# One comparison for the query and key masks of a head, with the complement taken in ScalarE's copy

### What does this kernel compute?

```python
q_assign = np.argmax(np.einsum('bhsd,hcd->bhsc', q_n, c_n), axis=-1)
k_assign = np.argmax(np.einsum('bhsd,hcd->bhsc', k_n, c_n), axis=-1)
mask = q_assign[:, :, :, None] == k_assign[:, :, None, :]
scores = scale * np.matmul(q, k.transpose(0, 1, 3, 2))
scores = np.where(mask, scores, -1000000000.0)
scores = scores - np.max(scores, axis=-1, keepdims=True)
attn = np.exp(scores)
attn = attn / (np.sum(attn, axis=-1, keepdims=True) + 1e-09)
x = np.matmul(attn, v)            # then turned to 1536 tokens x 512
...
h = x @ w_in                      # 512 -> 2048, piecewise curve
x = curve(h) @ w_out              # 2048 -> 512
...
xn = x / rms * rms_g              # second block, 512 -> 1536 -> 512
out = (silu(xn @ w_gate) * (xn @ w_val)) @ w_out2
```

### What does the change do?

The two comparisons of 96 elements per partition (not equal for the queries, equal for the keys) become one comparison by equality of 192 elements, which raises the semaphore by 2. The query columns thus hold the opposite of what they held. ScalarE's copy to stage becomes Identity with a scale and a bias per partition, from a new tile flip: -1 and 2^50 in partitions 0 to 15 (queries), 1 and 0 in partitions 16 to 31 (keys). Four memsets on VectorE fill flip at the start, the last two behind a wait for the first two. Head 0 keeps its two comparisons and its copy.

```diff
--- before.py
+++ after.py
@@ -139,6 +139,8 @@
         m1 = place("m1", [P, 2 * NT], F32, C0, 1472)
         m2 = place("m2", [P, 2 * NT], F32, C0, 1536)
         dsum = place("dsum", [P, 8], F32, C0, 1600)
+
+        flip = place("flip", [2 * NC, 2], F32, C0, 1632)
 
         aat = [A0]
 
@@ -220,6 +222,7 @@
         mask_made = sem("mask_made")
         mask_transposed = sem("mask_transposed")
         mask_staged = sem("mask_staged")
+        flips_made = sem("flips_made")
         scores_done = sem("scores_done")
         scores_cut = sem("scores_cut")
         probs_done = sem("probs_done")
@@ -1238,8 +1241,11 @@
                     if not on(fixed, "msk"):
                         return
                     act.wait_ge(mask_transposed, n + 3)
+                    if fixed == -1:
+                        act.wait_ge(flips_made, 2)
                     assembled()
-                    act.activation(two(stage[:, :]), ps_o[0:2 * NC, :, 0:HALF], ACT.Copy)\
+                    act.activation(two(stage[:, :]), ps_o[0:2 * NC, :, 0:HALF], ACT.Identity,
+                                   bias=flip[:, 1:2], scale=flip[:, 0:1])\
                        .then_inc(mask_staged, 1)
 
                 def first_t(i):
@@ -1739,6 +1745,12 @@
             for r, x in ((0, -float(D) ** -0.5), (1, 1.0)):
                 dve.memset(fold[r * D:(r + 1) * D, :], x)
             dve.memset(half[:, :], 0.5)
+            dve.memset(flip[:, 0:1], 1.0)
+            dve.memset(flip[:, 1:2], 0.0).then_inc(flips_made, 1)
+            dve.wait_ge(flips_made, 1)
+            for r in range(0, 2 * NC, 2 * NC):
+                dve.memset(flip[r:r + NC, 0:1], -1.0)
+                dve.memset(flip[r:r + NC, 1:2], FAR_ROOT).then_inc(flips_made, 1)
             for c in range(NC):
                 dve.memset(ramp[:, c:c + 1], float(NC - c))
             dve.memset(minn[:, :, :], 0.0).then_inc(constants_made, 1)
@@ -1812,8 +1824,14 @@
                     else:
                         dve.wait_ge(first_masks_cleared, 1)
                     first = m2[:, :].rearrange("p (t s) -> p t s", s=2)
+                    if fixed != -2:
+                        dve.tensor_tensor(mskin[:, :, :].rearrange("p t (s c) -> p (t s) c", s=2),
+                                          ramp[:, :].unsqueeze(1).to_broadcast([P, 2 * NT, NC]),
+                                          m2[:, :].unsqueeze(2).to_broadcast([P, 2 * NT, NC]),
+                                          ALU.is_equal).then_inc(mask_made, 2)
+                        return
                     for s, same in ((0, ALU.not_equal), (1, ALU.is_equal)):
-                        dve.tensor_tensor(masks0[:, s, :, D:D + NC] if fixed == -2 else mskin[:, :, s * NC:(s + 1) * NC],
+                        dve.tensor_tensor(masks0[:, s, :, D:D + NC],
                                           ramp[:, :].unsqueeze(1).to_broadcast([P, NT, NC]),
                                           first[:, :, s:s + 1].to_broadcast([P, NT, NC]),
                                           same).then_inc(mask_made, 1)
```

### What did one profiled run look like?

How to read it: one execution, slowest core, us unless ns; L and a number is a source line. 1 busy time by engine, 2 the same in 40 slices (tenths; PEclk the granted TensorE clock), 3 DMA queues, 4 the chain that set the end, 5 groups by cost and what they waited for, 6 DMA issues and landing times.

```text
span 807.6 us, 15425 instructions
## 1 busy us (share of the span) xinstructions
PE 796.6 (99%) x5378; PEld 732.1 (91%) x5378; DVE 644.8 (80%) x1224; ACT 489.3 (61%) x897; POOL 405.7 (50%) x362
## 2 busy tenths in 40 slices
PE   8999999999999999999999999999999999999998
PEld 7999999999988988998998999888999999999997
DVE  7999999999988886666666679997777887878666
ACT  4888888889987876655655678777432222222221
POOL 3143443165578855635444356954394763919000
PEclk9999999999999999999999999999999999999999
DMA  6774484474441102100200200110210202101102
GB/s 159 171 176 112 105 192 110 107 175 116 102 110 46 37 2 59 47 1 27 79 1 27 79 1 28 57 49 2 58 35 1 79 1 57 36 27 27 41 34 84
DMA packets 64995, 53.65 MB, mean 66 GB/s; under 512 B 30016, under 2 KB 52544, under 8 KB 64928
## 3 DMA queue, kind: packets, MB, share of 16 engines
q1 hardware_dynamic: 63824, 52.15, 24.8%
q10 hardware_dynamic: 1104, 0.62, 0.3%
HBM read 27.30 MB, written 3.15 MB: 38 GB/s over the span
## 4 chain that ended last, share of the span: by engine, by line
PE 89%; DVE 6%; ACT 2%; issue 2%; DVEq 0%; ACTq 0%
PE ps L932 33%; PE ps L960 14%; PE ps L974 12%; PE ps L758 8%; PE ps L741 8%; PE ps L708 5%; PE ps L711 4%; PE ps L804 1%; PE ps L805 1%; DVE gl L1988 1%; PE ps L781 1%; PE ps L675 1%; PE ps L827 1%; PE ps L725 1%; DVE xr L2007 0%
## 5 line engine op out<-in xcount | busy, mean ns | idle before, releaser
L932 PE MATMUL ps<-th,wh 128*128 128x256 f32 x840 | 238.9, 284 | 2.3 <-DVE pair L1919 1.7
L932 PE MATMUL ps<-tl,wh 128*128 128x256 f32 x840 | 237.7, 283 | 0.0
L932 PE MATMUL ps<-th,wl 128*128 128x256 f32 x840 | 237.7, 283 | 0.0
L932 PEld LDWEIGHTS ps<-th,wh 128*128 128x128 f32 x840 | 161.0, 192 | 5.8 <-DVE pair L1919 2.3
L932 PEld LDWEIGHTS ps<-tl,wh 128*128 128x128 f32 x840 | 161.0, 192 | 2.0
L932 PEld LDWEIGHTS ps<-th,wl 128*128 128x128 f32 x840 | 161.0, 192 | 0.0
L2489 POOL TENSOR_TENSOR wl<-wraw,wh 128x448 fp32r<-128x448 f32 x80 | 102.6, 1307 | 1.3
L1782 DVE TENSOR_SCALAR_CACHE_REDUCE sf<-ps 128x768 f32<-128x768 f32 x96 | 91.4, 954 | 12.8 <-PE ps L711 10.3
L1791 DVE TENSOR_TENSOR ptl<-ps,pth 128x512 fp32r<-128x512 f32 x144 | 94.9, 683 | 5.1 <-ACT pth L1181 4.8
L1181 ACT ACTIVATE pth<-ps 128x512 fp32r<-128x512 f32 x144 | 82.6, 588 | 23.3 <-PE ps L758 17.2
L1191 ACT ACTIVATE pbuf<-sf,minn 128x768 f32<-128x768 f32 x96 | 89.0, 928 | 2.9 <-DVE sf L1782 1.4
(11 more groups left out here) (157 smaller groups left out, 1788.2 us busy)
## 6 DMA issues: line engine op xcount, KB each, us to landing
k<-atile SPq DMA_DIRECT2D x30, 192.0 KB, 3.2
q<-atile SPq DMA_DIRECT2D x28, 192.0 KB, 3.3
o1raw<-in_moe_w_out SPq DMA_DIRECT2D x8, 512.0 KB, 3.8
vnat<-in_v SPq DMA_DIRECT2D x16, 192.0 KB, 3.2
wraw<-in_moe_w_in SPq DMA_DIRECT2D x24, 128.0 KB, 2.4
moved<-osb SPq DMA_DIRECT2D x16, 192.0 KB, 4.2
wraw<-in_moe_w_val SPq DMA_DIRECT2D x24, 128.0 KB, 2.5
o2raw<-in_moe_w_out SPq DMA_DIRECT2D x12, 256.0 KB, 2.9
```

What stands on the lines that cost most here:

```text
L932: last = pe.matmul(dst[:, 0:HC], a[w][:, j, kt, :], b[c][:, j, kt, :], start=(opened and kt == 0 and i == 0), stop=(kt == KH - 1 and i == ...
```

### How long did it take before?

| | before |
|---|---|
| median of 3 runs | 808.62 us |
| profiled execution | 809.41 us, span 807.6 us |
| TensorE (matmul / weight load) busy | 796.6 / 732.1 us (99% / 91%) |
| VectorE busy | 644.8 us (80%) |
| ScalarE busy | 489.3 us (61%) |
| GpSimd busy | 405.7 us (50%) |
| granted clock of TensorE | full in all slices |

### What did the forecast say?

The attention stage was taken as bound by TensorE and VectorE almost in step, VectorE's time only partly paid by the end. About half of 3 us saved, added costs hidden: 808.6 - 1.5, about 807.2 us; range 804.8 to 809.8 us.

### Faster or slower?

The edit hardly moved the run time (+0.29%).

The kernel after took 810.70 us (median of 22 runs, 809.35 to 812.90), the kernel before 807.84 us (22 runs beside them, 805.79 to 811.74): a ratio of 1.0029, 95% interval 1.0019 to 1.0038. It is slower by about 2.3 us. The profiled execution took 810.45 us, its span is 808.6 us.

A forecast was written before the change was run, and what follows sets the result against it.

The forecast's parts named there:

- TensorE and VectorE run almost in step, half of the saving reaches the end: Attention stage: TensorE has little room to come forward, so perhaps half of VectorE's saving reaches the end, about 1.5 us.
- The saving on VectorE: One of two comparisons of a head removed: 0.1 to 0.4 us a head, about 3 us over 14 or 15 heads.
- The copy costs at most 0.07 us a head, 1 us in all: ScalarE's copy to stage, given scale and bias per partition: at most 0.07 us a head longer, 1 us in all.
- The masks go on by a transfer for a head two blocks later: Attention stage, after ScalarE's copy: a transfer takes the masks on for a head two blocks later; no size given.
- The memsets are hidden: Kernel start: four memsets and their wait cost some 0.3 us on VectorE, which later idles 1.55 us, so should be hidden.
- The strongest way to the other side: Attention stage: ScalarE's slower copy delays cut and transposes 0.07 to 0.15 us a head: about 810.5 us; chance of slower 0.06.
- VectorE's wait inside the comparison: Attention stage: part of the two comparisons' 0.76 us a head is waiting, which one instruction may meet as well.

### Why was the prediction wrong?

The prediction was 807.2 us, a small gain inside half a per cent; measured was 810.70 us against 807.84, a ratio of 1.0029.

**The main cause.** The change costs in two places, and the larger loss is far from the attention stage. The smaller: ScalarE's copy of the turned masks reads a scale and a bias per partition and takes 0.985 us in place of 0.802 us; TensorE's product of probabilities and values writes the same PSUM tile and waits for the copy's end, so each of five odd blocks of the attention stage is 0.17 us longer, 0.9 us in all. The larger: in the second feed-forward block VectorE and GpSimd meet at 505 us, and if GpSimd starts first, VectorE's instruction there takes 1.60 us instead of 0.70 (in the changed kernel 1.40), and the kernel some 2 us more. The times of the unchanged kernel lie at two levels for it, about 807.5 and 810.3 us. It was at the lower one in 14 of its 22 runs here, the changed one in none of 22; that is 1.77 us of the 2.41 us between the means. With GpSimd made to wait at that place the unchanged kernel took 807.67 us and the changed one 808.75 us. Why the change makes GpSimd always the first there is shown in part only (under the memsets).

**"TensorE and VectorE run almost in step, half of the saving reaches the end."** The saving on VectorE was sized well, 1.9 us over eight heads for 0.1 to 0.4 us a head. But VectorE turned it into 1.0 us more waiting for scores. With the one comparison alone the attention stage became 0.1 us shorter (209.1 us from the first head's masks to the last one's, against 209.2), not 1.5.

**"The copy costs at most 0.07 us a head, 1 us in all."** This term was mis-sized. It was the difference of two other copies' times, 0.88 us with one operand per partition and 0.81 us with none; the new copy has two. With one operand the copy of the masks took 0.893 us, with two 0.985: 0.09 us each, 0.18 us a head.

**"The masks go on by a transfer for a head two blocks later", so the copy has time.** This is the step that failed in kind. Who needs the copy's result was asked, but not who needs the place that it reads. TensorE's next product writes the tile that the copy reads, and in the odd blocks it started 0.15 us after the copy's end both before and after, so there was no room. With four of TensorE's transposes moved ahead of the product, the changed kernel's first to last turning of masks took 209.3 us instead of 210.1, but the unchanged kernel took 208.9 us with the same move, so 0.4 us stayed.

**"The memsets are hidden."** They are, for what they do: with the memsets alone the masks were turned from 18.3 to 227.5 us, to 0.1 us as before. Yet that kernel took 810.42 us, and the unchanged one beside it 808.02 us. What the prediction put at nothing is that a few instructions more or fewer on VectorE (four memsets more, fifteen comparisons fewer) shift other work far behind them. An 8 KB fetch of instructions moves against the load of the tenth block of weights, for which GpSimd waits before it meets VectorE. In all eight traces with the fetch beside that load its two transfers of w_val took 2.6 to 2.9 us to land, in all nine others 2.3 to 2.5 us, and VectorE went first, where no wait was added, only in two of the eight. Where the fetch was put back to its old place by idle memsets, 11 of 36 runs came out at the lower level; where it was elsewhere, 4 of 82. That the fetch delays the load, which delays GpSimd, which lets VectorE go first, fits all this. It is not fully shown: the runs compared came from different chips, the unchanged kernel's own share went from 4 of 26 to 14 of 22 between sets, and with the fetch ahead of the load GpSimd's start still differed by 0.5 us between traces.

**The strongest way to the other side** was said to be ScalarE's copy, at 810.5 us, 0.07 to 0.15 us a head, by delaying the rounding and the exponentials. The engine was right and so nearly was the time (810.70 us), but the second is luck: the copy costs by another wait, TensorE's for the tile, and 0.9 us only; the rest is the meeting at 505 us. The range ended at 809.8 us and took no account of the two levels: three runs of the unchanged kernel, 807.35 to 811.01 us, already spread over more than half of its width.

Nor did VectorE's wait inside the comparison vanish, as the prediction allowed for: of the fifteen the seven that met at most a short rest of GpSimd's work took 0.36 us, the eight that began 0.3 to 0.5 us before the end of a GpSimd instruction took 0.54 to 0.73 us.

### What carries over to other kernels?

Before lengthening an instruction on an engine with idle time, ask who waits for the buffer that it reads, not only who waits for what it writes; a record of a pipelined matmul can cover the wait. When a kernel's times lie in groups, look first at the granted clock of each run, since a short fall of it can look like the slower group; then compare groups and find the place where they part before pricing a change of 0.3%: here one wait added between VectorE and GpSimd was worth 0.21% (1.7 us), twice what the change itself cost by its work (0.9 us). A change that adds or removes a few instructions on one engine can shift a fetch or a load elsewhere; run it once with nothing but the added instructions.

### What did the runs show of the hardware?

- Each scale or bias given per partition added 0.09 us to a ScalarE instruction of 768 elements (0.802, 0.893, 0.985 us for none, one, two), whichever of the two it was.
- A VectorE operation of 128x512 on two SBUF operands (gl) took 0.70 us when GpSimd's began 0.25 us after it and 1.60 us when it began 0.10 us before. The Trainium skill (SBUF — State Buffer, SBUF: two separate sides) says that of a VectorE instruction with two SBUF inputs and a GpSimd instruction that reads SBUF, whichever starts first has the shared pair of ports for the whole instruction, and the other waits. These traces agree: gl ended 0.55 us after the end of GpSimd's piece, whether that had begun 0.10 us (504.82 to 505.98, gl to 506.53 us) or 0.31 us ahead of it (505.46 to 506.62, gl to 507.16 us).
- The place of an 8 KB instruction fetch in the run moved with the number of VectorE's instructions: 2.3 us later in the kernel after (eleven fewer), 4.3 us later with the one comparison alone (fifteen fewer), 1.3 us earlier with the memsets alone (four more).
- In the profiled execution with the memsets and the copy by scale and bias, but two comparisons, TensorE's granted clock was at its half level of 1.2 GHz for a part of 20 to 24 us, after TensorE had waited 0.40 us before 19.52 us. In the kernel before it waited 0.40 us at the same place (before 19.18 us) and kept the full clock, so that wait alone does not tell. Pairs of score matmuls took 0.84 us there against 0.52, and 1.6 us were lost by the next head:

```profile
20.00:24.00 4.00, 4.00 (x20) 3.90 (x20) 2.77 (x8) 2.51 (x6) 1.52 (x2) 0.60 0.15 31
```

- A granted clock of 0.998 or less over a run went with the slower times: with GpSimd made to wait, the unchanged kernel took 806.95 to 808.03 us in ten runs at 0.999 or more, and 809.20 and 810.54 us in the two at 0.998 and 0.996.
